# A fused attention and feed-forward kernel: the value products of a half in one step, the units between them dealt anew

**Trace summary.** How to read it: one execution, slowest core, us unless ns; L and a number is a source line. 1 busy time by engine, 2 the same in 40 slices (tenths; PEclk the granted TensorE clock), 3 DMA queues, 4 the chain that set the end, 5 groups by cost and what they waited for, 6 DMA issues and landing times.

```text
span 998.7 us, 18146 instructions
## 1 busy us (share of the span) xinstructions
PE 958.6 (96%) x6592; PEld 854.7 (86%) x6592; DVE 647.2 (65%) x1628; ACT 415.8 (42%) x984; POOL 500.6 (50%) x592
## 2 busy tenths in 40 slices
PE   5989979999999999999999999999999999999998
PEld 3545558778787878888999999999999999999998
DVE  5989899889998989813333333323857647557544
ACT  4667577666766666524323232323312203102110
POOL 2668788676767657505434242433634515326312
PEclk9999999999999999999999999999999999999999
DMA  7589897858686877567272222222310200200001
GB/s 265 169 253 307 234 281 195 251 160 246 184 256 180 244 198 204 156 192 285 72 263 96 95 65 87 88 95 95 107 51 1 96 1 12 85 1 30 20 1 48
DMA packets 54648, 141.57 MB, mean 142 GB/s; under 512 B 8480, under 2 KB 23840, under 8 KB 52768
## 3 DMA queue, kind: packets, MB, share of 16 engines
q1 hardware_dynamic: 43568, 107.97, 34.3%
q10 hardware_dynamic: 10992, 32.45, 11.5%
HBM read 72.23 MB, written 25.69 MB: 98 GB/s over the span
## 4 chain that ended last, share of the span: by engine, by line
PE 72%; DVE 11%; DMA 8%; issue 3%; SPq 2%; ACT 2%; POOL 1%; ACTq 1%; POOLq 0%
PE psum L919 18%; PE psum L879 12%; PE psum L864 11%; PE psum L931 10%; PE psum L823 10%; PE psum L785 6%; PE psum L766 4%; DMA zbuf<-ybuf 4%; DVE nmx L1200 3%; DVE e_ring L1213 3%; DMA yp<-g_raw 2%; SPq L588 2%; DVE g_raw L1246 1%; DMA k_raw<-k 1%; PE psum L837 1%
## 5 line engine op out<-in xcount | busy, mean ns | idle before, releaser
L1424 POOL TENSOR_TENSOR g<-g_raw,g 128x288 fp32r<-128x288 f32 x160 | 133.6, 847 | 226.6 <-ACT g L1069 210.3
L1453 POOL TENSOR_SCALAR e_ring<-e_ring,rden,uni 128x576 f32<-128x576 f32 x144 | 119.3, 828 | 61.0 <-DVE rden L1224 53.4
L1022 ACT ACTIVATE e_ring<-psum,nmx 128x576 f32<-128x576 f32 x144 | 106.8, 742 | 74.1 <-DVE nmx L1200 73.7
L766 PE MATMUL psum<-ks,qs 128*128 128x288 f32 x640 | 125.9, 323 | 10.7 <-DVE qs L1189 8.8
L1065 ACT ACTIVATE g_raw<-psum 128x288 f32<-128x288 f32 x128 | 52.7, 412 | 178.4 <-PE psum L864 158.7
L766 PEld LDWEIGHTS psum<-ks,qs 128*128 128x128 f32 x640 | 95.7, 191 | 35.6 <-issue 28.8
L1200 DVE TENSOR_REDUCE nmx<-psum 128x1 f32<-128x576 f32 x144 | 108.6, 754 | 23.5 <-PE psum L766 22.8
L1246 DVE SCALAR_TENSOR_TENSOR g_raw<-g_raw,beta_sb,psum 128x288 f32<-128x288 f32 x128 | 64.9, 510 | 83.6 <-ACT g_raw L1065 83.2
L1213 DVE SCALAR_TENSOR_TENSOR e_ring<-psum,thr,e_ring 128x576 f32<-128x576 f32 x144 | 114.9, 798 | 3.3 <-ACT e_ring L1022 3.1
L785 PE MATMUL psum<-zbuf,vs 128*64 128x320 f32 (+1 forms) x640 | 105.7, 426 | 9.4 <-DMA zbuf<-ybuf 9.4
L1232 DVE STREAM_TRANSPOSE ybuf<-e_ring 128x576 f32<-128x576 f32 x144 | 110.6, 768 | 0.0
(11 more groups left out here) (91 smaller groups left out, 1379.9 us busy)
## 6 DMA issues: line engine op xcount, KB each, us to landing
zbuf<-ybuf SPq DMA_DIRECT2D x96, 180.0 KB, 4.0
zbuf<-ybuf SPq DMA_DIRECT2D x96, 144.0 KB, 4.2
xy<-xs SPq DMA_DIRECT2D x12, 1152.0 KB, 5.4
raw_a<-weights SPq DMA_DIRECT2D x49, 256.0 KB, 5.9
q_raw<-q ACTq DMA_DIRECT2D x16, 576.0 KB, 5.4
k_raw<-k ACTq DMA_DIRECT2D x15, 576.0 KB, 8.0
xs<-x_hl SPq DMA_DIRECT2D x28, 288.0 KB, 5.9
zbuf<-ybuf ACTq DMA_DIRECT2D x32, 180.0 KB, 5.2
```

What stands on the lines that cost most here:

```text
L766: last = mm(dst, qs[:, par, at:at + P], ks[:, par, part, h, cols], start=(m == 0), stop=(m == 2 * len(terms) - 1))
L1424: sub = lambda out_, a, hi: nc.gpsimd.tensor_tensor(out_, a, hi.bitcast(F32), ALU.subtract)
L1453: nc.gpsimd.tensor_scalar(e, e, rden[:, i:i + 1], uni[:, i:i + 1], ALU.mult, ALU.add)\
```

**Old kernel.**

| what | value |
|---|---|
| time, median of three (lowest to highest) | 1004.67 us (1003.89 to 1006.41) |
| the profiled execution's own time | 1000.88 us |
| its span | 998.7 us |
| PE busy | 958.6 us (96%) |
| DVE busy | 647.2 us (65%) |
| POOL busy | 500.6 us (50%) |
| ACT busy | 415.8 us (42%) |
| granted TensorE clock, mean | 0.995 of full |

**Task.**

```python
def _attn_ref(q, k, v, tau):
    scale = 1.0 / np.sqrt(q.shape[-1])
    scores = scale * np.matmul(q, k.transpose(0, 1, 3, 2))
    thresh = np.max(scores, axis=-1, keepdims=True) - tau
    scores = np.where(scores >= thresh, scores, -1000000000.0)
    scores = scores - np.max(scores, axis=-1, keepdims=True)
    attn = np.exp(scores)
    attn = attn / (np.sum(attn, axis=-1, keepdims=True) + 1e-09)
    return np.matmul(attn, v)

x = attn_out.transpose(0, 2, 1, 3).reshape(2304, 512)
h = x @ w_in                                   # 512 -> 2048
x = (np.maximum(h, 0) + alpha * np.minimum(h, 0)) @ w_out
y = ((x @ w1) * (x @ w2)) @ w3 @ w_out2        # 512 -> 1024 -> 1024 -> 512
```

**Change tried.** The five value products of a half were spread over two or three steps, two products to a step (`LAG_PV + k // 2`), so that a pair had value products in five steps of nine. Now all five of a half stand in one step, the two halves two steps apart, at `LAG_PV` and `LAG_PV + 2`. The copies of the results follow two steps behind each half, one step earlier than before; the offsets of the store and of GpSimd's part are raised by one, so that their steps stay. `SHARE`, the number of feed-forward units in each of the nine steps, counted from a pair's first score tile, has no units in the two steps with value products and more in others, 32 in all as before. `PRODUCT_SHARE` deals the same 64 weight products of the first steps a little differently.

```diff
-LAG_X = [LAG_PV + MAIN // 2 + 1, LAG_PV + MAIN + 1]
+PV_STEPS = [LAG_PV, LAG_PV + 2]
+LAG_X = [at + 2 for at in PV_STEPS]
...
-SHARE = [3, 2, 2, 5, 4, 6, 5, 3, 2]
+SHARE = [0, 3, 5, 5, 6, 5, 6, 0, 2]
...
-PRODUCT_SHARE = [1] + [2] * 15 + [0, 1, 0, 1, 1, 2, 2, 2, 2] * 3
+PRODUCT_SHARE = [1] + [2] * 15 + [0, 1, 0, 1, 2, 2, 2, 2, 2] * 2 + [0, 1, 0, 1, 2, 2, 2, 1]
...
-                for behind in (1, 6):
+                for behind in (1, 7):
                     n = pair_at(s, LAG_X[1] + behind)
                     if n is not None and by_pool(n) == (behind > 1):
                         store_x(n)
...
                 for k in range(N_PV):
-                    if pair_at(s, LAG_PV + k // 2) is not None:
-                        values_of(pair_at(s, LAG_PV + k // 2), k)
+                    if pair_at(s, PV_STEPS[k // (MAIN + 1)]) is not None:
+                        values_of(pair_at(s, PV_STEPS[k // (MAIN + 1)]), k)
...
-                n = pair_at(s, LAG_X[1] + 5)
+                n = pair_at(s, LAG_X[1] + 6)
                 if n is not None and by_pool(n):
                     x_lo(n)
```

**After the run.** New time over old: 1.0345, so slower.

The changed kernel takes 1041.46 us (median of 4, 1038.65 to 1043.49), the kernel before 1005.54 us beside it: a ratio of 1.0345, 95% interval 1.0298 to 1.0393. It is 3.4% slower; 995.5 us had been forecast.

The account below looks back on a forecast made before the run. The prediction took TensorE to pace the attention, the first 430 us: 13 us from fewer switches, less 4 us for uneven dealing and activation waits, net 9 us, giving 995.5 us, range 986 to 1005 us.

Parts of the forecast that it names:

- the double buffer of scores: Attention: should absorb most of the unevenness between a 3.4 us step of twenty value matmuls and four scores and DVE's 2.9 us tile.
- That term of 4 us: Attention: 4 us taken off for unevenness the score buffers don't absorb and feed-forward units waiting on DVE's activation.
- a net gain of 9 us: Attention: gain forecast from fewer switches, after 4 us taken off for uneven dealing and waiting feed-forward units.
- the 13 us: TensorE in the attention: gain from 48 fewer groups of value products over 16 pairs, 0.27 us each.
- The size of a switch: TensorE in the attention: 0.10 us for leaving value products plus 0.17 us for entering, 0.27 us a group.
- the smaller figure of the timeline: TensorE in the attention: 0.27 us a group, 13 us in all, held to because most weight-load idle time is hidden.
- the 0.63 us of idle weight loads: Weight loads around value products: idle 0.63 us a group over 50 groups; 30 us gain if all were lost time.
- The rival of the forecast: Attention: VectorE, 90% busy, starves in both long steps of each pair, 32 x 0.5 us; about 1012 us; slower 0.13.

**Why the prediction was wrong.**

**The step that failed.** The forecast reckoned 13 us gained from three switches fewer in each of 16 pairs and took off 4 us for uneven steps, since "the double buffer of scores should absorb most of this", and for units that wait for an activation. That term of 4 us failed: a net gain of 9 us was forecast and a loss of 36 us measured (1041.46 against 1005.54 us), so if the 13 us stand, it was 49 us. It had no term at all for value products that come ahead of their DMAs.

**The main cause.** Merging and dealing put two things on TensorE, which works in order, ahead of what they need, and everything behind them waited too. Late in the attention the sixth feed-forward unit of one step needs a PSUM bank (a part of the matmuls' output memory) that is read only once a DMA store has landed, one that took 8.89 us; TensorE waited 3.66 us there, 12.8 us at this unit in four such places, and its waits for activations went from 7.6 us to 28.2 us between 170 and 426 us. With the store issued earlier and from another buffer, so that a wrong tile was stored but TensorE's order untouched, the kernel took 1024.1 us, 17 us less, and this unit waited 0.8 to 0.9 us. Early, the second half's twenty value matmuls waited 4.26 us for their DMAs with the next tile's scores behind them, and VectorE was idle for 4.97 us. With the second half's products one step later the kernel took 1017.2 us, 24 us less. With one unit of 32 moved a few steps instead it took 1030.0 us, and with the second half later and the units dealt so that neither comes early 1001.9 us (997.3 us with the units dealt once more). The 1001.9 us are 40 us less than the changed kernel, more than the 36 us that the change had lost, and the kernel still had two merged groups in each pair.

**A smaller third part: two long steps in a row.** Half of the late pairs don't have the unit that waits for the store, and they still lost 11.6 of the 29.8 us that the late pairs lost. In them the step of six units and that of twenty value matmuls behind it took 3.40 and 3.56 us, where 2.37 and 2.37 to 2.93 us had been, and in one such pair VectorE was idle 0.94 and 1.10 us behind them while TensorE worked. The early store left these five pairs at 134.9 us; with the units dealt 4, 0, 4, 5, 6, 5, 4, 0, 4, thus four ahead of the group, they took 127.8 us, against 123.3 us before the change. How much of the 11.6 us is length and how much the shorter waits for activations in other steps of these pairs was not parted.

**The size of a switch: right, but not all of it is time.** Forecast were 0.27 us a group from the timeline. Twenty value matmuls in a row took 2.84 us, and at the rate of groups of eight they would take 3.07 us (20 x 1.23 / 8); over the one and a half groups saved in a half that is 0.15 us each, and 0.25 us with the 0.10 us of leaving. The kernels of 1001.9 and 997.3 us, with both waits mended and 48 groups fewer than before, kept PE busy 944.9 and 944.3 us where it had been 958.6 us, which is 14 us, near the 13 us forecast. Their times fell by 2.4 and 7.8 us only. Splitting each half's five products into three and two again, 32 groups more, cost 7.0 us over some ten late pairs in one execution, 0.35 us a group, but nothing in the first five, and the medians, 999.8 and 997.3 us, don't differ beyond their intervals. So TensorE was spared about what was forecast, and no run shows the whole of it as time. Taking the smaller figure of the timeline and not the 0.63 us of idle weight loads was right.

**The double buffer of scores: half right.** It was said to take up the difference between a step of 3.4 us and VectorE's 2.9 us. In the kernel of 1001.9 us, which has such steps between shorter ones, it does late: they took 2.71 and 2.67 us a tile there, and 2.73 and 3.53 us in pairs 1 to 5. It can't take up a wait of 3 to 4 us on top, nor a second long step right beside the first, nor a step with twenty value matmuls and three units: with the products merged and the units left where they had been the kernel took 1036.4 us, with 4.52 to 4.54 us for such a step in five of the late pairs, where 2.37 to 2.93 us had been.

**The rival of the forecast: right in part.** It named VectorE starving in both long steps of each pair for their length, half a microsecond each, 1012 us. Early the length cost next to nothing: moving the second half's group a step later, as long as before, took the early tile from 6.64 to 2.58 us and the one behind it from 2.38 to 4.15 us, 6.73 us for both in place of 9.02 us, and 6.63 us before the change. Late it was there, in the two long steps in a row above. But most of the loss that took the kernel to 1041 us is in the waits, which the rival did not name either.

**What could have been read.** The trace of the kernel before had both signs. Its value products already waited for their DMAs in the first pairs, five times and 8.7 us in all, in one place by 1.47 us with only four matmuls between those DMAs and the next scores; and ScalarE already waited 2.64 us for the store, of which TensorE felt 0.47 us because the unit in question stood a step later. The prediction took from the trace how long TensorE was busy, and did not set the new places of the work beside the times at which its inputs arrive.

**Left open.** The clock's share isn't settled, and it can be large. The granted clock was 0.92 between 40 and 170 us (before 0.97), and the products behind a wait took 4.5 us in place of 2.85 us. PE was busy 961.7 us in the changed kernel and 944.9 us in the kernel of 1001.9 us, for the same matmuls in as many groups: 16.8 us, an upper estimate of what the lower clock took of the 40 us between them. It falls behind the waits, so it went with them in each of these runs and none parts the two. Filling the wait with 36 extra matmuls brought the full clock back, but the kernel took 1043.9 us, since the twenty products then started 1.6 us later. Why merging alone came to 1036.4 us, 16 us more than its waits were reckoned at, is explained in part only, by those steps of 4.5 us and by a wait for DMAs of 7.77 us among the first pairs.

**What to carry to other kernels.**

When work on an in-order engine is regrouped, ask for each moved piece when its inputs arrive, not only how long it takes: a piece that comes one step early turns another engine's or a DMA's hidden lateness into idle time, and everything queued behind pays for it. Look in the trace before the change for small waits at the pieces that are to move (here 1.47 us and 0.47 us), and for the larger wait of the engine ahead of them (2.64 us). Look also for long steps that come to stand side by side. Keep the saving and mend the places: the same merging, three steps apart and with the units dealt so that none comes before its bank is free, took 997.3 us, and with the first five pairs split three and two 993.2 us (not told apart from 997.3 by the intervals), against 1005 us before.

**What the hardware showed that had not been expected.**

The granted clock falls behind waits, and not only behind long ones. The profile's PEclk is 1.00 between 170 and 430 us before the change and 0.96 after it, and value groups of twenty matmuls took 2.84 us at one place and 4.5 us behind a wait of 4.26 us. The four groups that came straight behind the step with the store's wait took 3.42, 3.80, 3.68 and 4.04 us. The page "TensorE: Matmul & The Clock Gate" of the Trainium skill (section "What's actually happening") says that the clock has a low level of 1.2 GHz and a high one of 2.4 GHz and that recent activity sets which; by that the group would take up to twice as long, and 4.5 against 2.85 us agrees. With the second half a step later the group still took 4.5 us although its own wait was 1.43 us; TensorE had waited 1.03 and 1.17 us in the 9 us before that.

The moves of the probabilities took 7.1 to 7.3 us to land from SP's queue and 6.2 to 7.2 us from ScalarE's between 70 and 90 us, where the windows view of the changed kernel gives a DMA share of 1.01 and 286 GB/s, by which the DMA engines were busy all of the time; over the whole run the medians are 3.9 us from SP's queue and 5.1 and 4.0 us from ScalarE's:

```profile
zbuf<-ybuf SPq DMA_DIRECT2D x4, 180.0 KB, 7.1
zbuf<-ybuf SPq DMA_DIRECT2D x4, 144.0 KB, 7.3
...
zbuf<-ybuf ACTq DMA_DIRECT2D x2, 180.0 KB, 6.2
```

"DMA: Bandwidth & Descriptors" of the Trainium skill (section "Issuing engines are not separate DMA queues") says that DMAs of all issuing engines run on the same 16 DMA engines and interleave; by that rule the moves share with the weight loads whichever queue issues them, and the trace agrees, since both queues' moves are slow in that stretch. That the weight loads are the cause was not tried. Landing is also not all of the lateness: SP issued the twelve moves of the two halves and two weight loads one behind the other from 66.97 to 77.45 us, 0.5 to 1.1 us each, and only the last move's 8.00 us behind that are the DMA itself.
